# Attention and two gated networks in float32: the first chunk's inverses in PSUM, its guards one unit at a time, and another order of TensorE's work in its drain

## The edit

In the first chunk the reciprocals of a pair are written to bank 4 of PSUM and read from there by the two normalising products; before, they went to SBUF. The guard of a pair was one operation on 128x2 and is now two on 128x1. Bank 4 held the transposed sinks, which move to the last 128 columns of bank 5, behind the scores of even units. Two waits come with this: the scores of an even unit u wait until the low parts of the pair three before are taken, and the transpose of the sinks waits until the slot's even unit is masked. In the drain, `early_hidden` stands behind the transposes and value products of its slot; before, it stood ahead of them.

```diff
-        EARLY_S_BANKS, EARLY_T_BANKS, EARLY_O_BANKS, EARLY_SINK_BANK = [5, 0], [6, 1], [O_BANK, 2], 4
+        EARLY_S_BANKS, EARLY_T_BANKS, EARLY_O_BANKS, EARLY_SINK_BANK = [5, 0], [6, 1], [O_BANK, 2], 5
+        EARLY_INVERSE_BANK = 4
+        EARLY_SINK_COLUMNS = slice(CH - P, CH)
...
-            def guard(u, units):
-                dve.wait_ge(exponents, u + units)
-                dve.tensor_scalar(guarded[:, u % 4:u % 4 + units], total[:, u % 4:u % 4 + units], 1e-9, None,
-                                  ALU.add).then_inc(softmax_steps, units)
+            def guard(u):
+                dve.wait_ge(exponents, u + 1)
+                dve.tensor_scalar(guarded[:, u % 4:u % 4 + 1], total[:, u % 4:u % 4 + 1], 1e-9, None, ALU.add).then_inc(softmax_steps, 1)
...
+            def invert_pair(p):
+                at = 2 * p % 4
+                dve.wait_ge(softmax_steps, 2 * p + 2)
+                wait_from(dve, normalised, 2 * p - 2)
+                dve.reciprocal(ps[:, EARLY_INVERSE_BANK, at:at + 2], guarded[:, at:at + 2]).then_inc(inverted, 2)
 
             def normalise_pair(p):
                 at, g = 2 * p % 4, p // 2
-                by = inverse[:, at:at + 2].unsqueeze(2)
+                by = ps[:, EARLY_INVERSE_BANK, at:at + 2].unsqueeze(2)
...
                 if divided is not None:
-                    guard(2 * divided, 2)
-                    invert(2 * divided, 2)
+                    guard(2 * divided)
+                    guard(2 * divided + 1)
+                    invert_pair(divided)
...
                 if u < CHUNK_UNITS:
                     wait_from(pe, masked, u - 1)
+                    if s_bank(u) == EARLY_SINK_BANK:
+
+                        wait_from(pe, pt_ready, u - 2 * T_LAG_EARLY)
...
                 if p % 2 == 1:
-                    pe.transpose(ps[0:GROUP * NS, EARLY_SINK_BANK, 0:P], probs_sink[:, p // 2 % 2, :], ident[:, :])
+
+                    pe.wait_ge(masked, min(2 * (p + T_LAG_EARLY) + 1, CHUNK_UNITS))
+                    pe.transpose(ps[0:GROUP * NS, EARLY_SINK_BANK, EARLY_SINK_COLUMNS], probs_sink[:, p // 2 % 2, :], ident[:, :])
...
-                if m == PAIRS:
-                    pe.wait_ge(masked, CHUNK_UNITS)
-                    pe.wait_ge(x_ready, 4 * READY_TILES)
-                if m >= PAIRS:
-                    early_hidden(0, m - PAIRS, whole)
                 if pair_at(m, T_LAG_EARLY) is not None:
                     transpose_pair(m - T_LAG_EARLY)
...
                 if pair_at(m, W_LAG_EARLY) is not None:
                     weigh(2 * (m - W_LAG_EARLY))
                     weigh(2 * (m - W_LAG_EARLY) + 1)
+                if m == PAIRS:
+                    pe.wait_ge(masked, CHUNK_UNITS)
+                    pe.wait_ge(x_ready, 4 * READY_TILES)
+                if m >= PAIRS:
+                    early_hidden(0, m - PAIRS, whole)
```

More of the change, by code:

```diff
@@ L461, in sinks_high @@
                     act.activation(pt_sink[row:row + GROUP * NS, g % 2, :], ps[0:GROUP * NS, bank, 2 * P:3 * P] if bank == ST_BANK
-                                   else ps[0:GROUP * NS, bank, 0:P], ACT.Copy)
+                                   else ps[0:GROUP * NS, bank, EARLY_SINK_COLUMNS], ACT.Copy)
             def transposed_high(u):
@@ L612, in pair_pt_low, with invert @@
                 if p % 2 == 1:
-                    sinks_low(p // 2, ps[0:GROUP * NS, EARLY_SINK_BANK, 0:P])
+                    sinks_low(p // 2, ps[0:GROUP * NS, EARLY_SINK_BANK, EARLY_SINK_COLUMNS])
                 dve.tensor_tensor(pt_lo[:, at:at + 2, :], ps[:, EARLY_T_BANKS[p % 2], :].rearrange("k (u q) -> k u q", u=2),
                                   pt_hi[:, at:at + 2, :].bitcast(F32), ALU.subtract).then_inc(pt_ready, 2)
-            def guard(u, units):
-                dve.wait_ge(exponents, u + units)
-                dve.tensor_scalar(guarded[:, u % 4:u % 4 + units], total[:, u % 4:u % 4 + units], 1e-9, None,
-                                  ALU.add).then_inc(softmax_steps, units)
[L622 to L626, removed]
+            def guard(u):
+                dve.wait_ge(exponents, u + 1)
+                dve.tensor_scalar(guarded[:, u % 4:u % 4 + 1], total[:, u % 4:u % 4 + 1], 1e-9, None, ALU.add).then_inc(softmax_steps, 1)
+            def invert(u):
+                dve.wait_ge(softmax_steps, u + 1)
+                dve.wait_ge(normalised, u - 3)
+                dve.reciprocal(inverse[:, u % 4:u % 4 + 1], guarded[:, u % 4:u % 4 + 1]).then_inc(inverted, 1)
+            def invert_pair(p):
[3 more added lines that the diff above has]
+                dve.reciprocal(ps[:, EARLY_INVERSE_BANK, at:at + 2], guarded[:, at:at + 2]).then_inc(inverted, 2)
             def normalise_pair(p):
                 at, g = 2 * p % 4, p // 2
-                by = inverse[:, at:at + 2].unsqueeze(2)
+                by = ps[:, EARLY_INVERSE_BANK, at:at + 2].unsqueeze(2)
                 sinks = probs_sink[:, g % 2, p % 2 * 2 * NS:p % 2 * 2 * NS + 2 * NS].rearrange("q (u s) -> q u s", u=2)
@@ L716, in attention_at @@
                     if off == OFF_NORMALISE and n < CHUNK_UNITS:
-                        guard(u, 1)
-                        invert(u, 1)
+                        guard(u)
+                        invert(u)
                         if u + 1 == TPS * H:
```

## The computation

```python
# attention: 2 batches, 8 heads, 768 tokens, head size 64, 4 sinks, window 128
scores = where(is_sink | in_window, q @ k.T / 8, -1e9)
a = exp(scores - max(scores))
a = a / (sum(a) + 1e-9)          # the sum with 1e-9 is the "guard"
x = (a @ v) as 1536 tokens x 512
# first network, 512 -> 2048 -> 512
h = x @ w_in;  x = (h * sigmoid(1.702 * h)) @ w_out
# second network, 512 -> 1536 -> 512
out = (sigmoid(x @ w_gate) * (x @ w_val)) @ w_out2
```

## The kernel as it stood

| | |
|---|---|
| time, median of 3 | 709.9 us |
| the profiled execution's own time | 709.95 us |
| its span | 708.2 us |
| TensorE busy | 686.6 us (97%) |
| VectorE busy | 280.9 us (40%) |
| ScalarE busy | 394.8 us (56%) |
| GpSimd busy | 360.0 us (51%) |
| mean granted TensorE clock | 0.994 |

### Profiler output for the unedited kernel

One profiled execution on the slowest core, in us unless ns is written; L12 is line 12 of the kernel. 1 busy time (PEld: TensorE's weight loads), 2 busy tenths in 40 slices (PEclk: granted clock), 3 DMA queues, 4 the chain that ended last, 5 costly groups with the idle time before them and its releaser, 6 DMA issues.

```text
span 708.2 us, 10591 instructions
## 1 busy us (share of the span) xinstructions
PE 686.6 (97%) x3634; PEld 563.0 (80%) x3634; DVE 280.9 (40%) x737; ACT 394.8 (56%) x838; POOL 360.0 (51%) x423
## 2 busy tenths in 40 slices
PE   7987899999999999999999999999999999999997
PEld 5766788887888888788888788878878888788886
DVE  7999334444443333244444443334232222311112
ACT  4877456766656655367666666565444434433321
POOL 6565246547555464366456565444344455544530
PEclk9999899999999999999999999999999999999999
DMA  6533132353334232143334523311133333232001
GB/s 173 180 106 123 52 119 83 112 164 107 120 116 135 75 104 90 54 144 116 119 113 141 164 60 118 119 61 60 59 120 95 113 119 135 90 133 90 1 1 60
DMA packets 23798, 73.41 MB, mean 104 GB/s; under 512 B 3616, under 2 KB 3616, under 8 KB 23744
## 3 DMA queue, kind: packets, MB, share of 16 engines
q1 hardware_dynamic: 23424, 72.20, 31.1%
q10 hardware_dynamic: 320, 0.52, 0.3%
HBM read 69.57 MB, written 3.15 MB: 103 GB/s over the span
## 4 chain that ended last, share of the span: by engine, by line
PE 87%; DVE 1%; ACT 1%; issue 1%; ACTq 0%
PE ps L821 22%; PE ps L822 21%; PE ps L823 21%; PE ps L896 5%; PE ps L897 5%; PE ps L898 5%; PE ps L806 1%; PE ps L808 1%; PE ps L807 1%; PE ps L770 1%; PE ps L771 1%; PE ps L780 1%; PE ps L781 1%; PE ps L815 1%; DVE g_lo L657 0%
## 5 line engine op out<-in xcount | busy, mean ns | idle before, releaser
L384 POOL TENSOR_TENSOR w_lo<-w_raw,w_hi 128x256 fp32r<-128x256 f32 (+1 forms) x336 | 278.9, 862 | 271.3 <-ACT w_hi L433 270.9
L821 PE MATMUL ps<-x_hi,w_hi 128*128 128x512 f32 (+2 forms) x488 | 197.7, 405 | 3.5 <-issue 3.5
L822 PE MATMUL ps<-x_lo,w_hi 128*128 128x512 f32 (+2 forms) x488 | 190.1, 390 | 0.0
L823 PE MATMUL ps<-x_hi,w_lo 128*128 128x512 f32 (+2 forms) x488 | 189.6, 388 | 0.0
L433 ACT ACTIVATE w_hi<-w_raw 128x1024 fp32r<-128x1024 f32 (+1 forms) x84 | 104.3, 1242 | 43.1 <-PE ps L898 26.5
L652 DVE SCALAR_TENSOR_TENSOR ps<-squashed,ps 128x512 f32<-128x512 f32 x84 | 58.2, 692 | 152.1 <-PE ps L823 88.5
L457 ACT ACTIVATE g_hi<-ps 128x512 fp32r<-128x512 f32 x84 | 50.1, 597 | 111.1 <-DVE ps L652 111.1
L823 PEld LDWEIGHTS ps<-x_hi,w_lo 128*128 128x128 f32 x488 | 91.9, 188 | 19.8
L821 PEld LDWEIGHTS ps<-x_hi,w_hi 128*128 128x128 f32 x488 | 91.9, 188 | 17.5 <-issue 4.4
L822 PEld LDWEIGHTS ps<-x_lo,w_hi 128*128 128x128 f32 x488 | 92.3, 189 | 12.7
L821 PE MATMUL ps<-g_hi,w_hi 128*128 128x512 f32 x192 | 76.2, 397 | 2.6 <-DVE g_lo L657 2.5
(11 more groups left out here) (81 smaller groups left out, 984.8 us busy)
## 6 DMA issues: line engine op xcount, KB each, us to landing
w_raw<-in_w SPq DMA_DIRECT2D x36, 768.0 KB, 4.4
w_raw<-in_w SPq DMA_DIRECT2D x48, 512.0 KB, 3.3
q_raw<-in_q_t SPq DMA_DIRECT2D x48, 128.0 KB, 3.7
k_raw<-in_k_t SPq DMA_DIRECT2D x44, 128.0 KB, 3.6
v_raw<-in_v_t SPq DMA_DIRECT2D x12, 256.0 KB, 3.8
out_x<-out_sb SPq DMA_DIRECT2D x12, 256.0 KB, 2.3
k_raw<-in_k_t ACTq DMA_DIRECT2D x4, 128.0 KB, 3.5
v_sink_raw<-in_v_sink SPq DMA_DIRECT2D x2, 160.0 KB, 3.1
```

Of the source, the lines that this page charges most:

```text
L384: pool.tensor_tensor(w_lo[:, slot, at:at + part], w_raw[:, slot, at:at + part], w_hi[:, slot, at:at + part].bitcast(F32), ALU.subtract).th ...
L821: pe.matmul(ps[:, bank, to], hi, act_hi, start=first, stop=False, skip_group_check=True)
L822: pe.matmul(ps[:, bank, to], hi, act_lo, start=False, stop=False, skip_group_check=True)
L823: return pe.matmul(ps[:, bank, to], lo, act_hi, start=False, stop=last, skip_group_check=True)
```

## Timing with the edit

About level: a run takes 0.42% less time than it did.

| | before | after |
|---|---|---|
| time, median | 709.17 us (17 runs, 706.49 to 712.3) | 706.25 us (17 runs, 705.11 to 709.1) |
| ratio | | 0.9958, 95% interval 0.9944 to 0.9972 |
| the profiled execution's own time | 709.95 us | 706.4 us |
| its span | 708.2 us | 704.6 us |
| first mask to last mask of the first chunk | 54.94 us | 54.74 us |

The change takes about 3.0 us off, 0.42%. The chunk's attention, at which most of the change aims, is 0.2 us shorter between its first and last mask; the rest of the 3.6 us between the two spans lies in the drain (1.8 us) and behind it (1.7 us). These are single profiled executions: the changed kernel with the old drain has the same attention, and its masks took 53.75 us.

What follows compares the result with a forecast made beforehand. VectorE was taken to set the pace up to about 66 us, TensorE from there. The sum 8.3 - 4.5 + 1.3, about 5 us less, gave 704.9 us, range 701 to 709 us.

Steps and rivals of the forecast that it cites:

- 8.3 us saved in VectorE's small operations: First chunk: guards 0.35 us less and the sinks' product 0.17 us less per slot, over 16 slots 8.3 us.
- 4.5 us given back to a new wait: First chunk: even unit's scores wait for low parts, leaving VectorE 0.64 us without scores in some 7 slots, 4.5 us.
- 1.3 us saved in the drain: Drain: moved work fills about half of TensorE's 2.65 us standing, later network products fill waits, about 1.3 us less.
- The attention part: First chunk's attention: quicker small VectorE operations less the new score wait, 3.8 us less.
- Small operations held by GpSimd: First chunk: GpSimd seems to hold the 649 ns pair guard; two guards on 128x1 cost about 0.3 us.
- VectorE's savings were counted whole: First chunk: VectorE sets the slots' pace up to about 66 us, then TensorE, so savings reach the end whole.
- a sinks' product still held from PSUM: First chunk, slower case: GpSimd holds the product (5.6 us saved), score wait bare in 14 slots (9 us), about 713 us.

Runs made afterwards that it cites:

- the early gap filled: The changed kernel with eight more idle TensorE products at the end of the third slot, in the 1.95 us gap: 706.79 us, ratio 0.9972 to the kernel before.

## Afterwards

### Why the prediction was right, and where its terms were off

The prediction said 704.9 us (701 to 709), about 5 us less; measured were 706.25 us, 3.0 us less (ratio 0.9958, interval 0.9944 to 0.9972). The direction and the range held. The gain of 0.42% falls into the class "within 0.5%", which had been given 0.27, and not into "faster by over 0.5%", which had 0.64. The sum was made of three terms: 8.3 us saved in VectorE's small operations, 4.5 us given back to a new wait, 1.3 us saved in the drain. The first two were too small (10.9 and 5.3 us were measured), the third can't be settled to better than 0.8 to 2.4 us, and a fourth, 5.4 us, was left out. The attention part was to give 3.8 us net and gave 0.6 us (708.45 us with the old drain order), so it is in part luck that the total came out right in its direction and range: what was missed there was made up by the drain and by what lies behind it.

**The main cause.** The change makes VectorE's work in the first chunk 10.9 us shorter and has it wait 10.7 us longer, 5.3 us of it for scores and 5.4 us for ScalarE's high parts, so that the chunk's masks take 54.74 us in place of 54.94. What is left over needs both parts of the change: with everything but the drain order the kernel took 708.45 us (ratio 0.9992), with the drain order alone 709.42 us (1.0008), with both 706.25. The part of it that the profiles place in the drain is that TensorE stands 1.81 us between the last mask and the first gate, where it stood 3.61 us.

**Small operations held by GpSimd: right, and larger than said.** It was said that the guard is held by GpSimd's operations and that a guard on one column isn't. In the kernel before, each guard that overlapped an operation of GpSimd ended 0.02 to 0.03 us behind it, and the two that overlapped none took 0.16 us. With the change a pair's guards went from 649 ns to two of 146, the sinks' product from 446 to 157 ns; the prediction had priced the latter at 281 ns by another, longer operation that reads PSUM. Over 15 pairs that is 10.9 us. Guards of one column alone, on the kernel before, gave 703.84 us (0.994). The hold needs both, two columns and a result in SBUF: in the changed kernel one guard on 128x2 took 796 ns with its result in SBUF (the kernel 712.18 us) and 159 ns with its result in PSUM (705.8 us). In the Trainium skill, "SBUF — State Buffer", section "Who interferes with whom", says that VectorE and GpSimd share a pair of ports, which VectorE needs for two inputs in SBUF or in a two-port mode, and that the second to come is blocked for the whole instruction; "VectorE: DVE Perf Modes", section "Mode 2×_2P", gives a two-port mode to a tensor_scalar with both operands in SBUF whose outermost dimension other than 1 is even, or odd and equal in source and result; a single column has no such dimension. The durations here agree: 1 column 146 ns, 2 columns with PSUM 159 ns, 2 columns in SBUF 796 ns, and the product with one input in PSUM 157 ns.

**The wait of the scores: right in kind, 5.3 us in place of 4.5.** VectorE's low parts of the transposed pair come nearly last in a slot, and the next scores now start behind them; the trace has 0.66 us bare per such slot, close to the 0.64 us read from the kernel before (which was counted from the start of the guard at 58.98 us; the mask itself ended at 59.05), and the idle time ahead of the masks rose from 1.5 to 6.8 us. The prediction counted 7 such slots, the timeline has 8.

**The step that failed: VectorE's savings were counted whole.** The prediction took VectorE to set the pace of every slot, so it compared VectorE's savings with the price of one wait, and did not follow the other engines through the slot once VectorE was quicker. In the changed kernel VectorE comes to the sinks' low parts before ScalarE's high parts are there, and stands 5.6 us in seven slots, as against 0.2 us before. In such a slot the transpose of the sinks waits until the even unit is masked, since it writes the bank of that unit's scores; behind it ScalarE takes 0.54 us for the sinks and 0.60 us for the pair. This second new wait had no term in the sum, but taking it out doesn't end the standing: with the sinks left in their old bank and both new waits gone, VectorE still stood 3.9 us in seven slots, now behind a ScalarE that was busy 9.4 to 9.8 of every 10 us from 30 to 60 us. How much of the 5.6 us the second wait adds by itself is open, as no run takes it out alone. With VectorE's small operations still held it does matter: the bank move alone brought 3.8 us of this standing, where there was none before.

**What the bank move costs by itself.** The move of the sinks and its two waits, put alone on the kernel before, took 718.93 us: 10.8 us more by the ratio (1.0152). With the sinks left where they were and everything else of the change kept, at the price of grouping the idle products, it took 701.7 us (0.9905). So the change pays about 4 of a possible 7 us for a free bank. The score wait can account for most of it: in the profile without the two waits VectorE's idle time ahead of the masks fell back from 6.8 to 1.5 us, and the chunk's masks took 48.96 us in place of 54.74.

**The drain: right in kind, its size not settled.** The network products do fill TensorE's waits: between the last mask and the first gate 1.8 us went. The order has only a part in this. On the kernel before it took that stretch from 15.94 to 15.55 us, and the time did not move (1.0008): the product that was moved away had covered VectorE's held guard (0.84 us) and sinks' product (1.05 us), and without it TensorE stood 1.83 us at that place. The mean clock from 65 to 75 us was 0.83 in both. With quick operations the order took the stretch from 14.93 to 14.14 us, 0.8 us, and by the ratios of the two kernels it was worth 2.4 us; the prediction had said 1.3.

Another 1.7 us of the two profiles' difference lies behind the first gate, where the kernel before had its first products at the lower of the two clock levels (0.63 us each after the first) and the changed one had them at the upper (0.40 us). This part isn't tied to the drain order: the kernel with one-unit guards alone had the old order and the upper clock there, and the changed kernel with the early gap filled had the new order, a clock of 0.87 from 80 to 90 us and 628.58 us from the first gate to the end, where the changed kernel had 626.94. Whether it is in the medians is open.

**What the prediction named as the way to a slower time** was a sinks' product still held from PSUM. It didn't come: 157 ns. The clock from 10 to 20 us, which fell to 0.83 in the changed kernel's profile behind a 1.95 us wait of TensorE, was not foreseen; with the gap filled the kernel took 706.79 us, no gain.

### What to carry to other kernels

When an operation's cost is a hold by another engine, look for the smallest change of its operands that ends it: here one column at a time, or a result in PSUM. A scarce bank that is freed by stacking two uses in another costs every wait that keeps the two apart, and each of them has to be followed through all engines of a slot, with the saved time already taken out. Before such a price is paid, try the cheap part alone: one-unit guards on the kernel before took 703.84 us, the whole change 706.25 us (the intervals overlap). A saving on the pacing engine brings up the next limit: here first a load that had landed in time before (putting later loads behind it gave about 2 us in two kernels, each time with overlapping intervals), then ScalarE.

### What the runs showed of the hardware that was not expected

- An addition on 128x2 took 796 ns with its result in SBUF and 159 ns with it in PSUM, in two kernels with the same operations on GpSimd.
- A hold can last nearly a whole operation of the other engine: with only the bank move added, a guard that started 0.07 us after GpSimd's 1.29 us operation took 1.25 us.
- With the drain order alone changed, a wait of 1.83 us of TensorE was followed by a granted clock of 0.69 over 5 us; in the kernel before, after a wait of 2.65 us, it was 0.79 and 0.87 in two such stretches. The mean over the 10 us was 0.83 in both, and the times did not differ (1.0008).
